# Two q buffers, a reordered load queue, and first-batch work moved between engines, in a fused attention and MLP kernel

**Profile.** One profiled execution on the slowest core, in us unless ns is written; L12 is line 12 of the kernel. 1 busy time (PEld: TensorE's weight loads), 2 busy tenths in 40 slices (PEclk: granted clock), 3 DMA queues, 4 the chain that ended last, 5 costly groups with the idle time before them and its releaser, 6 DMA issues.

```text
span 530.9 us, 6937 instructions
## 1 busy us (share of the span) xinstructions
PE 474.9 (89%) x2588; PEld 421.9 (79%) x2588; DVE 309.2 (58%) x576; ACT 242.8 (46%) x516; POOL 74.5 (14%) x111
## 2 busy tenths in 40 slices
PE   7487877988699999898599999898999999899996
PEld 6254744766699999686499999877789999699996
DVE  5576867898245435899335533789956333783211
ACT  3276574867133433784423333386734332541221
POOL 0000000543000000164100000044500000470000
PEclk9898998999799999998989999999999999999999
DMA  8952110000400010000300002000000000000000
GB/s 234 353 147 69 48 30 0 26 1 3 113 1 0 1 37 24 14 26 1 107 7 2 1 0 61 0 19 19 1 1 1 16 0 16 13 1 1 15 16 12
DMA packets 14320, 19.09 MB, mean 36 GB/s; under 512 B 1360, under 2 KB 12368, under 8 KB 14288
## 3 DMA queue, kind: packets, MB, share of 16 engines
q1 hardware_dynamic: 14144, 18.66, 11.7%
q10 hardware_dynamic: 144, 0.00, 0.0%
HBM read 16.43 MB, written 2.23 MB: 35 GB/s over the span
## 4 chain that ended last, share of the span: by engine, by line
PE 66%; DVE 18%; ACT 7%; issue 4%; DMA 3%; SPq 1%; POOL 1%; DVEq 0%; ACTq 0%
PE bank L1041 18%; PE bank L1043 17%; PE bank L1042 17%; PE bank L1077 3%; PE bank L1090 3%; DVE den L819 3%; DVE val L911 2%; DVE k_lo L878 2%; PE bank L1100 2%; DMA kraw<-kT 2%; PE bank L1185 2%; PE bank L1124 2%; DVE bn L901 2%; PE bank L1186 2%; PE bank L1063 1%
## 5 line engine op out<-in xcount | busy, mean ns | idle before, releaser
L1041 PE MATMUL bank<-ws_hi,vn_hi 128*128 128x384 f32 (+1 forms) x384 | 130.5, 340 | 1.6 <-POOL vn_lo L483 1.2
L1042 PE MATMUL bank<-ws_lo,vn_hi 128*128 128x384 f32 (+1 forms) x384 | 127.6, 332 | 0.0
L1043 PE MATMUL bank<-ws_hi,vn_lo 128*128 128x384 f32 (+1 forms) x384 | 127.5, 332 | 0.0
L1041 PEld LDWEIGHTS bank<-ws_hi,vn_hi 128*128 128x128 f32 x384 | 73.5, 191 | 4.3 <-POOL vn_lo L483 2.1
L1042 PEld LDWEIGHTS bank<-ws_lo,vn_hi 128*128 128x128 f32 x384 | 73.6, 192 | 1.3
L1043 PEld LDWEIGHTS bank<-ws_hi,vn_lo 128*128 128x128 f32 x384 | 73.4, 191 | 0.0
L578 ACT ACTIVATE k<-bank 128x384 f32<-128x384 f32 (+1 forms) x96 | 45.0, 468 | 46.9 <-PE bank L1043 46.6
L476 POOL TENSOR_TENSOR rstd<-mv,scalars 128x1 f32<-128x1 f32 x36 | 8.2, 226 | 394.3 <-DVE mv L905 394.3
L615 ACT ACTIVATE u<-bank 128x384 f32<-128x384 f32 (+1 forms) x48 | 22.7, 473 | 89.1 <-PE bank L1043 89.0
L1041 PE MATMUL bank<-xk_hi,wk_hi 128*128 128x384 f32 (+1 forms) x96 | 41.3, 430 | 13.9 <-DVE xk_lo L845 13.9
L935 DVE TENSOR_TENSOR gt_lo<-gt,gt_hi 128x384 fp32r<-128x384 f32 (+1 forms) x48 | 25.6, 534 | 47.2 <-ACT gt_hi L501 47.2
(11 more groups left out here) (116 smaller groups left out, 916.8 us busy)
## 6 DMA issues: line engine op xcount, KB each, us to landing
ws<-wsT SPq DMA_DIRECT2D x8, 544.0 KB, 10.8
qraw<-qT SPq DMA_DIRECT2D x16, 192.0 KB, 3.4
vraw<-vx SPq DMA_DIRECT2D x4, 520.0 KB, 5.2
kraw<-kT SPq DMA_DIRECT2D x3, 544.0 KB, 4.5
outT<-ob SPq DMA_DIRECT2D x8, 192.0 KB, 1.9
qraw<-qT SPq DMA_DIRECT2D x8, 160.0 KB, 3.2
outT<-ob SPq DMA_DIRECT2D x4, 160.0 KB, 1.8
raw_both<-wsT SPq DMA_DIRECT2D x2, 272.0 KB, 16.1
```

Source lines behind the costliest of these rows:

```text
L1041: mm(dst, w[0], x[0], start=start, stop=False)
L1042: mm(dst, w[0], x[1], start=False, stop=False)
L1043: return mm(dst, w[1], x[0], start=False, stop=stop)
```

**Old kernel.**

- time, median of 3 runs: 536.72 us (532.74 to 537.07)
- profiled execution: 533.05 us, span 530.9 us
- mean granted TensorE clock: 0.97 of full
- PE busy: 474.9 us, 89%
- DVE busy: 309.2 us, 58%
- ACT busy: 242.8 us, 46%
- POOL busy: 74.5 us, 14%
- DMA: 19.09 MB, mean 36 GB/s

**Computes.**

```python
phi(x) = einsum('...i,...j->...ij', x @ S1.T, x @ S2.T).reshape(64)      # per head
kv, z = einsum('sf,sd->fd', phi(k), v), phi(k).sum(tokens)
x = (phi(q) @ kv) / (phi(q) @ z + 1e-6)                                  # heads side by side: 1088 x 128
x_prev = shift x down by one token
xk, xr = mu_k * x + (1 - mu_k) * x_prev, mu_r * x + (1 - mu_r) * x_prev
y = sigmoid(xr @ w_r) * (relu(xk @ w_k) ** 2 @ w_v)                      # 128 -> 1024 -> 128
h = relu(y @ w_in); u, v = h[:, :512], h[:, 512:]
v_n = (v - mean) / sqrt(var + 1e-6)
out = (u * (w_spatial @ v_n + b_spatial)) @ w_out                        # w_spatial 1088 x 1088
```

**Patch.** There are two `qraw` buffers with a semaphore each, taken in turn, so that the load of a group waits for the features of the group before the last. The next batch's third q load goes behind two stores. The queue's opening order puts w_in, w_out and the first spatial tile ahead of w_v and w_r; `s12` is issued by ScalarE. v, w_v and w_out are laid out on the host so that each partition reads one run, and v is one load. All 24 squares of batch 0 are made by ScalarE. The splits of w_in and w_out and the rounded part of spatial tile 0 are made in the lead, where both `den` copies now go before the two `xT` copies. The rounded parts of spatial tiles 2 to 7 are copied by GpSimd, and the remaining splits have new slots.

```diff
-FIRST_SQUARES = "AD" * (UPS // 2)
+FIRST_SQUARES = "A" * UPS
...
-FIRST_HI = {0: "win", 1: "wout", 2: ("ws", 0), 4: ("ws", 1), 6: ("ws", 2), 8: ("ws", 3), 10: ("ws", 4),
-            12: ("ws", 5), 14: ("ws", 6), 16: ("ws", 7), 18: "both", 19: "bias", 20: "wv"}
-FIRST_LO = {0: "ones", 1: "win", 2: "wout", 3: ("ws", 0), 5: ("ws", 1), 7: ("ws", 2), 9: ("ws", 3), 11: ("ws", 4),
-            13: ("ws", 5), 15: ("ws", 6), 17: ("ws", 7), 19: "both", 20: "bias", 21: "wv"}
+HI_POOL = (2, 3, 4, 5, 6, 7)
+FIRST_HI = {1: ("ws", 1), 18: "both", 19: "bias", 21: "wv"}
+FIRST_LO = {0: "ones", 1: ("ws", 0), 2: ("ws", 1), 5: ("ws", 2), 6: ("ws", 3), 7: ("ws", 4), 10: ("ws", 5),
+            14: ("ws", 6), 15: ("ws", 7), 18: "both", 20: "bias", 22: "wv"}
...
-    qraw = put("qraw", [P, PAIRS, GMAX], F32)
+    qraws = [put(f"qraw{n}", [P, PAIRS, GMAX], F32) for n in range(2)]
...
         def load_v(b):
-            sp.dma_start(vraw[:, 0:FULL, :], vx[b, 0:FULL * P, :].rearrange("(t p) c -> p t c", p=P)) \
-              .then_inc(sm["v_in"], 16)
-            sp.dma_start(vraw[0:HALFT, FULL, :], vx[b, FULL * P:S, :]).then_inc(sm["v_in"], 16)
+            sp.dma_start(vraw[:, :, :], vx[b]).then_inc(sm["v_in"], 16)
 
         def load_q(b, g):
 
             t0, n = tok(g)
-            wait(sp, sm["qf_set"], PAIRS * (b * NG + g))
+            G = b * NG + g
+            wait(sp, sm["qf_set"], PAIRS * (G - 1))
             for half in range(2):
-                sp.dma_start(qraw[64 * half:64 * half + 64, :, 0:n],
+                sp.dma_start(qraws[G % 2][64 * half:64 * half + 64, :, 0:n],
                              qT[b, :, t0:t0 + n].rearrange("(c r) t -> r c t", c=PAIRS)) \
-                  .then_inc(sm["q_in"], 16)
+                  .then_inc(sm[f"q_in{G % 2}"], 16)
...
-        sp.dma_start(s_small[:, :], s12).then_inc(sm["w_s"], 16)
...
         sp.dma_start(raw_wk[:, :], w_k).then_inc(sm["w_k"], 16)
+        sp.dma_start(raw_win[:, :], w_in).then_inc(sm["w_in"], 16)
+        sp.dma_start(raw_wout[:, :, :], w_out).then_inc(sm["w_out"], 16)
+        sp.dma_start(raw_ws[0][:, :], wsT[0:P, :]).then_inc(sm["w_sp0"], 16)
+        sp.dma_start(raw_wv[:, :, :], w_v).then_inc(sm["w_v"], 16)
         sp.dma_start(wr[:, :], w_r).then_inc(sm["w_r"], 16)
-        sp.dma_start(raw_wv[:, :, :], w_v.rearrange("(j p) n -> p j n", p=P)).then_inc(sm["w_v"], 16)
-        sp.dma_start(raw_win[:, :], w_in).then_inc(sm["w_in"], 16)
-        sp.dma_start(raw_wout[:, :, :], w_out.rearrange("(j p) n -> p j n", p=P)).then_inc(sm["w_out"], 16)
-        for s in range(2):
-            sp.dma_start(raw_ws[s][:, :], wsT[P * s:P * s + P, :]).then_inc(sm[f"w_sp{s}"], 16)
+        sp.dma_start(raw_ws[1][:, :], wsT[P:2 * P, :]).then_inc(sm["w_sp1"], 16)
         load_q(0, 1)
...
-            load_q(i, 2)
             if lead:
                 load_q(i + 1, 0)
                 load_kv(i + 1)
                 load_q(i + 1, 1)
             if spatial:
-                for g in range(NG):
-                    store(i, g)
-
+                store(i, 0)
+                store(i, 1)
+            if lead:
+                load_q(i + 1, 2)
+            if spatial:
+                store(i, 2)
+
+        load_q(0, 2)
...
+        for s in HI_POOL:
+            pool.wait_ge(sm[f"w_sp{s}"], 16)
+            g_.tensor_copy(ws_hi[s][:, :], raw_ws[s][:, :]).then_inc(sm["wsp_hi_pool"], 1)
+
         pool.wait_ge(sm["scalars_set"], 1)
...
                 weight_hi(wk[0][:, :], raw_wk[:, :], "w_k", 16, "wk_hi_set")
-                q_out(0, n, 0)
-                q_out(0, n, 1)
+                split_hi("win")
+                split_hi("wout")
+                for p in range(PAIRS):
+                    den_copy(0, n, p)
+                for p in range(PAIRS):
+                    num_copy(0, n, p)
+                split_hi(("ws", 0))
                 mix_hi(0, n, 0)
...
                 kv_mask()
+                split_lo("win")
                 divide(0, n, 0)
                 divide(0, n, 1)
                 mix_k(0, n, 0)
                 mix_lo(0, n, 0)
+                split_lo("wout")
...
-                    pe.wait_ge(sm["q_in"], 32 * (G + 1))
+                    pe.wait_ge(sm[f"q_in{G % 2}"], 32 * (G // 2 + 1))
```

More of the change, by code:

```diff
@@ L338, in build @@
     KV_COL = (0, P)
-    sem_names = """w_q w_k w_v w_r w_in w_out w_s w_sp0 w_sp1 w_sp2 w_sp3 w_sp4 w_sp5 w_sp6 w_sp7 w_sp8 w_b w_mu
-        k_first0 k_first1 k_first2 k_in v_in q_in ob_free
+    sem_names = """w_q w_k w_v w_r w_in w_out w_s w_sp0 w_sp1 w_sp2 w_sp3 w_sp4 w_sp5 w_sp6 w_sp7 w_sp8 w_b w_mu wsp_hi_pool
+        k_first0 k_first1 k_first2 k_in v_in q_in0 q_in1 ob_free
         a_full a_drained kv_full nd_full down_used s_full out_used
@@ L501, in copy @@
             return sc.activation(dst, src, ACT.Copy)
+        act.dma_start(s_small[:, :], s12).then_inc(sm["w_s"], 16)
         act.dma_start(mu[:, :], x_mu).then_inc(sm["w_mu"], 16)
@@ L556, in q_b, with den_copy, num_copy, q_out @@
                 copy(pair_place(kind, p)[1][:, 0:n], pb[:, 0:n]).then_inc(sm["a_drained"], 1)
-            def q_out(G, n, p):
+            def den_copy(G, n, p):
                 act.wait_ge(sm["nd_full"], PAIRS * G + p + 1)
                 if p == 0:
-                    act.wait_ge(sm["x_prev"], G + 1)
[L563 to L567, removed]
+                    wait(act, sm["x_set"], G)
+                sc.activation(den[64 * p:64 * p + 64, 0:n], pair_place(kind, p)[0][64:128, 0:n], ACT.Copy, bias=1e-6) \
+                  .then_inc(sm["den_out"], 1)
+            def num_copy(G, n, p):
+                if p == 0:
+                    act.wait_ge(sm["x_prev"], G + 1)
+                copy(xT[64 * p:64 * p + 64, 1:1 + n], pair_place(kind, p)[0][0:64, 0:n]).then_inc(sm["nd_out"], 1)
+            def q_out(G, n, p):
+                den_copy(G, n, p)
+                num_copy(G, n, p)
             def mix_hi(G, n, g):
@@ L770, in split_lo @@
                 s = what[1]
-                weight_lo(ws_lo[s][:, :], raw_ws[s][:, :], ws_hi[s][:, :], "wsp_hi", s + 1, "wsp_lo")
+                made, count = ("wsp_hi_pool", HI_POOL.index(s) + 1) if s in HI_POOL else ("wsp_hi", s + 1)
+                weight_lo(ws_lo[s][:, :], raw_ws[s][:, :], ws_hi[s][:, :], made, count, "wsp_lo")
         def stages(i, kind):
@@ L1069, in k_values @@
                 if g == 0:
-                    pe.wait_ge(sm["v_in"], 32 * (kb + 1))
+                    pe.wait_ge(sm["v_in"], 16 * (kb + 1))
                     wait(pe, sm["nd_out"], kb * NG * PAIRS)
@@ L1088, in q_expand @@
                 wait(pe, sm["nd_out"], PAIRS * G + p - overlap(kind))
-                a = pair_place(kind, p)[0]
+                a, qraw = pair_place(kind, p)[0], qraws[G % 2]
                 mm(a[:, 0:n], sq[0:64, 0, :], qraw[0:64, p, 0:n], start=True, stop=True)
@@ L1299 @@
     v_tokens = v.transpose(0, 2, 1, 3).reshape(B, S, PAIRS, 2 * HD)
+    v_tiles = np.zeros((B, NT * P, PAIRS, VW), np.float32)
+    v_tiles[:, 0:S] = np.concatenate([v_tokens, np.ones((B, S, PAIRS, 1), np.float32)], axis=3)
     arrays = {
@@ L1302 @@
         "kT": c(k.transpose(0, 1, 3, 2)).reshape(B, D, S),
-        "vx": c(np.concatenate([v_tokens, np.ones((B, S, PAIRS, 1), np.float32)], axis=3)).reshape(B, S, PAIRS * VW),
+        "vx": c(v_tiles.reshape(B, NT, P, PAIRS * VW).transpose(0, 2, 1, 3)),
         "s12": c(np.concatenate([np.concatenate([S1.T, S2.T], axis=1)] * H)),
         "x_mu": c(np.stack([moe_mu_k, moe_mu_r], axis=1)),
-        "w_k": c(moe_w_k), "w_v": c(moe_w_v), "w_r": c(moe_w_r), "w_in": c(moe2_w_in), "w_out": c(moe2_w_out),
+        "w_k": c(moe_w_k), "w_v": c(moe_w_v.reshape(NFF, P, D).transpose(1, 0, 2)), "w_r": c(moe_w_r),
+        "w_in": c(moe2_w_in), "w_out": c(moe2_w_out.reshape(NC, P, D).transpose(1, 0, 2)),
         "wsT": c(moe2_w_spatial.T),
```

**After the run.** The kernel now needs 5.4% less time.

| | before | after |
|---|---|---|
| time, median | 535.84 us (532.74 to 537.07) | 507.69 us (504.15 to 514.61) |
| ratio, 95% interval | | 0.946 [0.938, 0.955] |
| span of the profiled execution | 530.9 us | 502.3 us |
| PE busy | 474.9 us | 466.0 us |
| mean granted clock | 0.97 | 0.99 |

The ratio leaves out the slow execution of 514.61 us, which the median takes in. A second comparison, on another chip, gave 508.52 us against 532.60, ratio 0.956 [0.950, 0.963]. The forecast of 519 us (510 to 528) had the direction right and was 11 us too cautious.

What follows compares the result with a forecast made beforehand. TensorE is busy 89% of the span, so only its idle time can be taken back: 10 (k loads) + 6 (first batch) + 1.5 (lead) = 17.5 us from 536.7, so 519 us, range 510 to 528.

Steps and rivals of the forecast that it cites:

- The k loads: Later batches: TensorE's 12.1 us of waits for kraw give back 10 us; part may return as waits for xk_lo.
- The third wait for k: One of TensorE's three waits for kraw, taken to be the first load of the program, which stays small.
- The first stage and the lead: First batch: 6 us of 9.8 us waiting for VectorE's squares; lead: 1.5 us from den copies, shorter v load, one issue less.
- VectorE's squares: First batch: TensorE waits 9.8 us in four waits for them, held up by divisions and ws_lo splits; 6 us taken back.
- GpSimd's copies: First batch: a copy at 1088 elements takes an estimated 1.5 to 3 us, in time for splits over ten slots.
- other-side case: Two extra splits wait in the lead for late weights, GpSimd's copies slow VectorE, ws_lo delays every division: 541 us.

**Why the prediction was right in direction and too cautious in size.**

**The main cause.** The change made the kernel 28 us faster (24 us on a second chip), and most of it, 16 to 17 us, came from two k loads, those of batches 2 and 3, that had been issued late. With one q buffer a q load in SyncE's in-order queue waited some 30 us for the features of the group before it; the next batch's k load stood behind it and was issued 1.1 us after TensorE had run out of work. With two q buffers k is issued 12 us ahead of its use. When the kernel before got the two buffers alone, it took 521.1 us instead of 533.4 on one chip, and its stages with the k loads 199.5 us instead of 216.6. When only that wait was put back into the changed kernel, it took 527.4 us instead of 508.5 on the same chip. When only the k load was moved ahead of the q load in the kernel before, with one buffer, those stages took the same 199.5 us; its time is open (529.7, 531.6, 531.5 and 518.3 us), since its lead and first stage were 13.7 us longer in the trace.

**The k loads: forecast 10 us, measured 16 to 17. This is the step that failed.** The forecast counted the 12.1 us of direct waits and then took some off, since "VectorE loses the pause in which it caught up, so part may return as waits for xk_lo". Nothing returned: from the end of the first stage on, the waits for xk_lo (the rest of the split operand of the channel mix) were 7.4 us before and after. And a second cost was left out. Each wait of about 6 us was followed by matmuls at half clock (granted clock 0.52 and 0.50 in the first 4 to 5 us behind them). The two stretches that hold the waits were 7.7 and 9.3 us longer than without them: 11.1 us idle, and 5.9 us of longer busy time (50.4 and 52.4 us against 48.5, mean granted clock 0.94 against 1.00), of which about 1 us came from another half-clock piece just ahead. The third wait for k, which the forecast took for the program's first load, was batch 1's, and at 0.4 us as small as forecast. In the kernel before, the matmuls behind the first long wait show the half clock (start us, us, with the idle time ahead), and so do two stretches behind it (columns as in the tables of stretches):

```profile
137.23 1.51 PE L1063 MATMUL bank<-sk,kraw 128*128 128x64 f32 x6 [5.76 <-DMA kraw<-kT]
...
140.25 0.52 PE L1043 MATMUL bank<-ws_hi,vn_lo 128*128 128x384 f32 x1
140.56 0.52 PE L1041 MATMUL bank<-ws_hi,vn_hi 128*128 128x384 f32 x1
...
141.31 0.34 PE L1041 MATMUL bank<-ws_hi,vn_hi 128*128 128x384 f32 x1
141.48 0.34 PE L1042 MATMUL bank<-ws_lo,vn_hi 128*128 128x384 f32 x1
```

```profile
137.20:141.20 4.00, 3.97 (x15) 4.00 (x16) 2.06 (x4) 0.33 (x1) 0.00 (x0) 0.52 0.23 65
141.20:145.00 3.80, 3.80 (x23) 3.64 (x22) 0.86 (x2) 0.00 (x0) 0.00 (x0) 1.00 0.00 0
```

The matmuls started 0.31 us apart for about 4 us, at a granted clock of 0.52, then 0.17 us apart at 1.00: the clock's levels of 1.2 and 2.4 GHz. The Trainium skill, in "TensorE: Matmul & The Clock Gate", section "What's actually happening", says that the throttled state is the default and that activity releases it; the trace agrees, for the granted clock was already down to 0.74 in the mean from 131.5 to 137.2 us, while TensorE waited, and it came back while TensorE worked. Idle time of the bottleneck engine has to be priced with what follows it.

**The first stage and the lead: forecast 7.5 us, measured between 5 and 11.5.** By the traces it was 10.5 us and 1.0 us, which makes up the other 4 us of the 11 by which the forecast was short. The first stage had 6.7 us less idle time, near the forecast 6; another 3.8 us were shorter busy time for as many matmuls, at a granted clock of 0.96 against 0.91, which the forecast put at nothing. Whether the edit or the execution gave that is open. By time, the changed kernel with the late q wait put back was 5.3 us faster than the kernel before (527.4 against 532.6 us, 3 to 10 us by the interval). That understates this part, since the same edit made batch 1's k load late as well (a wait of 1.8 us in the first stage). That VectorE's squares were what TensorE waited for was right, but not that moving them was worth something by itself: with the squares alone moved to ScalarE the kernel took 533.5 us, like the kernel before, and the wait went to xk_lo (5.1 us new) and to ScalarE's squares (1.9 us). With the squares given back to VectorE the changed kernel took 512.5 us, 4 to 5 us more than without, and TensorE's wait for them came back with 6.4 us; but it ran on another chip, its ratio of 0.962 [0.956, 0.969] overlaps the change's second one of 0.956, and of the longer time in its first stage 4.8 us were busy time at a lower clock. So that the squares are worth something once the copies and splits around them are gone too is likely and not shown. How the gain divides between the parts is not settled: the splits put back into the first stage gave 0.961 with a wide interval, the rounded copies put back on ScalarE 0.953, and neither can be told from both measurements of the change (0.946 and 0.956).

**GpSimd's copies: forecast 1.5 to 3 us each, measured 1.1 to 1.8 us.** They were in time: VectorE's splits waited for none of them. The forecast's other-side case (541 us, a time given without a sum) named them as what would slow VectorE, and they did: three VectorE operations beside them took 4.2 us instead of 1.7. The Trainium skill, in "SBUF — State Buffer", section "🔬 SBUF: two separate sides", says that VectorE and GpSimd share one pair of ports as an exclusive lock, which a VectorE operation takes if it has two SBUF inputs, while GpSimd reads SBUF, or runs in a 2-port mode. The two operations with two such inputs agree: 1.59 and 1.37 us, and 0.68 and 0.62 with GpSimd idle. The third, with one input, went from 0.41 to 1.24 us, and no run shows in which mode it ran. On TensorE's side no cost is seen: with the copies back on ScalarE it waited 17.6 us for xk_lo, with them on GpSimd 17.3.

**The range.** 510 to 528 us missed 507.7. With 17 us for the k loads in place of 10, the same sum gives 512 us, inside the range.

**What to carry to other kernels.**

Look in an in-order load queue for the long row in front of a load that the bottleneck engine waits for: what it waits for need not have anything to do with that load, and either a second buffer or another order frees it (here both took 17 us off the stages behind; only for the buffers does the time show it too). Price a wait of TensorE by comparing the stage with one that has no wait, busy time included, not by the wait alone: here the waits were 11 us and the cost about 16. A wait of the bottleneck for one engine's operation is a gain only when the next thing it needs comes sooner as well; moved by itself, that operation gave nothing here (533.5 us with and without).

**What the runs showed of the hardware.**

- The clock in the lead and the first stage differs between executions with the same work. The lead's 36 k-value matmuls (L1077), first in the kernel before, then in the one with only the squares moved, whose lead is the same (start us, us, line):

```profile
10.11 4.37 PE L1077 MATMUL bank<-vraw,kp 128*128 128x65 f32 x36 [1.09 <-DMA vraw<-vx]
```

```profile
11.60 8.13 PE L1077 MATMUL bank<-vraw,kp 128*128 128x65 f32 x36
```

  Almost twice as long, which fits the lower of the two clock levels, though the profile of the second lists a granted clock of 1.00 for its first 20 us. The kernel before with the k load moved ahead, whose lead is the same too, also took 8.13 us, and that with two q buffers 7.20. The first xk_lo, which ends the lead, came about 6 us later (28.85 against 22.61 us). A difference of under 5 us in the first stage can hide behind that; the full stages, in contrast, took 199.5 us in five traces without a late k load and 200.5 and 200.6 us in two more, each with one short stretch at half clock.
- With the squares of batch 0 shared again in the changed kernel, 1.3 us more of TensorE's waits in the first stage came with 4.8 us of longer busy time at a lower clock (0.89 against 0.96). With one trace of each, how much of that the edit causes is open.
- GpSimd copied 128x1088 float32 into fp32r in 1.1 us in three of six copies, and in 1.80 us in one that ran beside VectorE's splits, while a subtraction of 128x512 took it 1.35 us.
